# Block-sparse attention, a three-way max layer and routed experts on one core: gate columns accumulated by column groups, and another order of the first steps

**Profile.** How to read it: one execution, slowest core, us unless ns; L and a number is a source line. 1 busy time by engine, 2 the same in 40 slices (tenths; PEclk the granted TensorE clock), 3 DMA queues, 4 the chain that set the end, 5 groups by cost and what they waited for, 6 DMA issues and landing times.

```text
span 456.6 us, 10572 instructions
## 1 busy us (share of the span) xinstructions
PE 436.7 (96%) x3578; PEld 388.9 (85%) x3579; DVE 221.4 (48%) x554; ACT 175.3 (38%) x470; POOL 75.9 (17%) x81
## 2 busy tenths in 40 slices
PE   1799999999999999999999999999999999999994
PEld 1589899999999999999999998788887888877773
DVE  4879843473444244434225666752222222274762
ACT  4778624442433333334222543222222222453641
POOL 0313733330011000000000100211111111111111
PEclk9999999999999999999999999999999999999998
DMA  8999503611311031120015512481111010117400
GB/s 273 352 316 352 168 26 112 221 32 30 122 30 30 30 127 43 27 97 1 0 60 210 219 46 71 142 320 47 46 46 44 25 32 37 41 46 250 161 0 3
DMA packets 22483, 48.34 MB, mean 106 GB/s; under 512 B 3900, under 2 KB 8764, under 8 KB 22448
## 3 DMA queue, kind: packets, MB, share of 16 engines
q1 hardware_dynamic: 20048, 41.62, 26.9%
q0 software_dynamic: 2400, 6.24, 4.1%
HBM read 39.51 MB, written 9.96 MB: 108 GB/s over the span
## 4 chain that ended last, share of the span: by engine, by line
PE 91%; DVE 3%; issue 2%; ACT 2%; DVEq 1%; DMA 1%; POOL 0%; POOLq 0%; SPq 0%
PE bank L739 33%; PE pair L847 14%; PE bank L837 12%; PE bank L760 11%; PE pair L826 4%; PE bank L811 4%; PE pair L612 3%; PE bank L659 3%; PE bank L798 3%; PE bank L644 2%; PE pair L792 1%; DMA k_all<-k_all_dram 1%; DVE probs L1190 1%; ACT probs L960 1%; ACT w_hi L996 1%
## 5 line engine op out<-in xcount | busy, mean ns | idle before, releaser
L739 PE MATMUL bank<-x_hi,w_hi 128*128 128x256 f32 x432 | 125.5, 291 | 0.9 <-DVE x_lo L1214 0.3
L739 PE MATMUL bank<-x_lo,w_hi 128*128 128x256 f32 x432 | 121.9, 282 | 0.0
L739 PE MATMUL bank<-x_hi,w_lo 128*128 128x256 f32 x432 | 121.8, 282 | 0.0
L739 PEld LDWEIGHTS bank<-x_hi,w_hi 128*128 128x128 f32 x432 | 81.7, 189 | 3.8 <-issue 2.2
L739 PEld LDWEIGHTS bank<-x_hi,w_lo 128*128 128x128 f32 x432 | 81.7, 189 | 0.0
L739 PEld LDWEIGHTS bank<-x_lo,w_hi 128*128 128x128 f32 x432 | 81.5, 189 | 0.0
L1705 POOL TENSOR_TENSOR probs<-probs,rowinv 128x480 f32<-128x480 f32 x24 | 25.3, 1056 | 174.6 <-DVE rowinv L1209 174.6
L1431 DVE TENSOR_TENSOR u_lo<-bank,u_hi 128x512 fp32r<-128x512 f32 x28 | 19.3, 691 | 63.6 <-ACT u_hi L1063 63.6
L1746 POOL DMA_INDIRECT rows<-x_rows,index_next x16 | 16.7, 1041 | 174.6 <-DVE index_next L1436 121.4
L1067 ACT ACTIVATE up<-bank 128x512 f32<-128x512 f32 x28 | 16.8, 599 | 72.9 <-PE bank L837 56.1
L1258 DVE TENSOR_TENSOR h_m<-h_a,bank 128x256 f32<-128x256 f32 x36 | 15.1, 420 | 55.8 <-PE bank L739 46.4
(11 more groups left out here) (239 smaller groups left out, 792.6 us busy)
## 6 DMA issues: line engine op xcount, KB each, us to landing
e_raw<-experts_dram SPq DMA_DIRECT2D x24, 512.0 KB, 7.9
v_w<-v_dram SPq DMA_DIRECT2D x24, 192.0 KB, 2.9
w_raw<-ffn_w_dram SPq DMA_DIRECT2D x5, 768.0 KB, 10.7
k_all<-k_all_dram SPq DMA_DIRECT2D x8, 400.0 KB, 4.3
q_t<-q_dram SPq DMA_DIRECT2D x24, 128.0 KB, 3.5
x_rows<-y_rows SPq DMA_DIRECT2D x12, 256.0 KB, 2.9
out_dram<-y_rows SPq DMA_DIRECT2D x12, 256.0 KB, 2.9
v_nat<-v_nat_dram SPq DMA_DIRECT2D x3, 512.0 KB, 6.3
```

Of the source, the lines that this page charges most:

```text
L739: mm = pe.matmul(ring_of(gr, n)[:, 0:GT], w_parts[a][:, f, (w * KD + k) * P:(w * KD + k + 1) * P], x_parts[c][:, gr % XS, k, :], start=i = ...
```

**Starting point.**

| | before |
|---|---|
| median of 3 runs | 459.39 us |
| runs | 459.68, 459.39, 458.14 us |
| the profiled execution | 458.44 us, span 456.6 us |
| busy PE | 436.7 us (96%) |
| busy DVE | 221.4 us (48%) |
| busy ACT | 175.3 us (38%) |
| busy POOL | 75.9 us (17%) |
| share of the chain that ended last: PE | 91% |
| share of that chain: DVE, ACT, DMA | 3%, 2%, 1% |

**Computes.**

```python
def attention(q, k, v):                      # 2 x 8 heads, 768 positions, 64 wide, float32
    block, window = 32, 16
    k_sum = k.reshape(B, H, nb, block, D).max(axis=3)
    v_sum = v.reshape(B, H, nb, block, D).mean(axis=3)
    scores_l = where(abs(i - j) < window, scale * q @ k.T, -1e9)
    scores_s = scale * q @ k_sum.T + log(block)
    a = softmax(concat([scores_l, scores_s]))
    return a @ concat([v, v_sum])

x = attention(q, k, v)                       # as 1536 tokens x 512
h = maximum(maximum(x @ w1, x @ w2), x @ w3) # 768 wide
x = h @ w_out                                # 512 wide

compute = x @ w_skip > 0                     # the gate: 8 experts and one skip column
e = argmax(x @ w_gate)                       # one expert of 8 for each token
y = gate_w * (maximum(x @ w1[e], 0) @ w2[e]) # 512 -> 1024 -> 512
out = x + y where compute, else x
```

**Change tried.** The gate columns: before, four matmuls at a time (one for each quarter of the model width) wrote their partial sums into four strips of 32 partitions, for each half of the 768 rows; after a copy, a matmul with a selection matrix added the strips and turned the result. Now the four quarters are accumulated in place: the six pieces of 128 rows take four column groups of the array (strips of 32 partitions) and two ranges of columns, 24 matmuls in all, and two transposes turn the result. The copies of the transposed down weights are laid out as four full rows instead of eight halves.

The order ahead of step 4: VectorE finds the keys' maximum of pair 1 before the row maximum of step 0, places keys 2 before it inverts the sums of step 0, places the means of pair 0 (ScalarE did), moves the keys of step 4 behind the inversion of step 3 and the keys of step 5 behind all first weights, at the very end. ScalarE places windows 2 before the exponentials of step 0, and splits the first weights' first two thirds earlier. TensorE takes one of the value sums before the scores of step 3, and the values of step 1 before the scores of step 4.

```diff
--- before.py
+++ after.py
@@ -137,7 +137,7 @@
         at["v_all"] = at["top"]
         v_nat = place("v_nat", [P, VT, DM])
         v_all = [place(f"v_all{i}", [P, S], F32, "v_all") for i in range(2)]
-        wo_t = [place(f"wo_t{i}", [P, FHALF], F32, "v_all") for i in range(6)]
+        wo_t = [place(f"wo_t{i}", [P, FF], F32, "v_all") for i in range(3)]
         assert max(at["top"], at["v_all"]) <= ATTENTION + 4 * SET
 
         at["top"] = at["block"] = ATTENTION + 4 * SET
@@ -159,10 +159,9 @@
         h_m = [place(f"h_m{i}", [P, GT]) for i in range(2)]
         ident = place("ident", [P, P])
         gate_w = place("gate_w", [P, KD, 32])
-        gate_sel = place("gate_sel", [P, NG])
         at["early_a"] = at["top"]
-        wo_t += [place(f"wo_t{i}", [P, FHALF]) for i in range(6, 2 * KD)]
-        gate_part = place("gate_part", [P, FHALF])
+        wo_t.append(place("wo_t3", [P, FF]))
+        gate_t = place("gate_t", [P, 2 * P])
         EARLY_END = at["top"]
         logits = place("logits", [P, NT, NL])
         y_rows = [place(f"y_rows{i}", [P, DM]) for i in range(TPG)]
@@ -312,8 +311,9 @@
         ps_vsum = bank[2]
         ps_sums = [bank[1][32 * p:32 * p + NSUM, 0:P] for p in range(PPB)]
         ps_outs = [bank[i][:, 0:GT] for i in (3, 4)]
-        ps_gate_part = bank[4][:, 0:FHALF]
-        ps_gate_rows = bank[4][:, FHALF:FHALF + KF * NG].rearrange("p (k n) -> p k n", k=KF)
+        ps_gate_t = bank[4][:, 0:2 * P]
+        ps_gate_turned = bank[4][:, 2 * P:2 * P + KF * 32]
+        ps_gate_rows = ps_gate_turned.rearrange("p (k n) -> p k n", k=KF)[:, :, 0:NG]
         ps_ring = [bank[i] for i in (6, 7, 1)]
         a_ps_ranks = bank[2][:, 0:(ET + 1) * NE].rearrange("p (t n) -> p t n", t=ET + 1)
         a_ps_found = bank[3][:, 0:2 * EB].rearrange("p (a n) -> p a n", a=2)
@@ -356,7 +356,7 @@
         bank_read = (h_a_done, h_ab_done, h_done)
         h_hi_done, h_lo_done = sem("h_hi_done"), sem("h_lo_done")
         y_done = sem("y_done")
-        wo_t_in, gate_part_done, gate_part_copied = sem("wo_t_in"), sem("gate_part_done"), sem("gate_part_copied")
+        wo_t_in, gate_t_done, gate_t_copied = sem("wo_t_in"), sem("gate_t_done"), sem("gate_t_copied")
         gate_rows_done, gate_rows_hi, gate_rows_lo = sem("gate_rows_done"), sem("gate_rows_hi"), sem("gate_rows_lo")
         y_stored = [sem(f"y_stored{i}") for i in range(TPG)]
         logits_kept = sem("logits_kept")
@@ -507,8 +507,8 @@
 
             def load_turned_out():
                 sp.wait_ge(v_nat_summed, 1)
-                for i in range(2 * KD):
-                    sp.dma_start(wo_t[i][:], dram["wo_t"][i]).then_inc(wo_t_in, 16)
+                for k in range(KD):
+                    sp.dma_start(wo_t[k][:], dram["wo_t"][k]).then_inc(wo_t_in, 16)
 
             def store_rows(gr):
                 for t in range(TPG):
@@ -557,8 +557,7 @@
             load_values(7)
             load_weights(6)
             load_weights(7)
-            for name, t in (("gate_w", gate_w), ("gate_sel", gate_sel)):
-                sp.dma_start(t[:], dram[name]).then_inc(gate_w_in, 16)
+            sp.dma_start(gate_w[:], dram["gate_w"]).then_inc(gate_w_in, 16)
             load_turned_out()
             for name, t in (("upper", upper), ("iota_p", iota_p), ("iota_b", iota_b), ("iota_e", iota_e),
                             ("row1", row1), ("lower8", lower8)):
@@ -683,12 +682,9 @@
                 else:
                     down_unit(gr, n - UPS)
                 if gr == 0 and n == 13:
-                    gate_partial(0)
+                    gate_columns()
                 if gr == 0 and n == 15:
-                    gate_sum(0)
-                    gate_partial(1)
-                if gr == 0 and n == 17:
-                    gate_sum(1)
+                    turn_gate()
 
             def bank_free(gr, n):
 
@@ -700,23 +696,21 @@
                     else:
                         pe.wait_ge(y_done, DOWNS * gr + n - UPS + 1)
 
-            def gate_partial(j):
-
-                if j == 0:
-                    pe.wait_ge(wo_t_in, 2 * KD * 16)
-                    pe.wait_ge(gate_w_in, 2 * 16)
-                for k in range(KD):
-                    mm = pe.matmul(ps_gate_part[32 * k:32 * k + 32, :], gate_w[:, k, :], wo_t[j * KD + k][:],
-                                   start=True, stop=True)
-                mm.then_inc(gate_part_done, 1)
-
-            def gate_sum(j):
-
-                pe.wait_ge(gate_part_copied, j + 1)
-                for c in range(KF // 2):
-                    mm = pe.matmul(ps_gate_rows[:, KF // 2 * j + c, :], gate_part[:, c * P:(c + 1) * P], gate_sel[:],
-                                   start=True, stop=True)
-                mm.then_inc(gate_rows_done, 1)
+            def gate_columns():
+
+                pe.wait_ge(wo_t_in, KD * 16)
+                pe.wait_ge(gate_w_in, 16)
+                for k, f in [(k, f) for fs in (range(4), range(4, KF)) for k in range(KD) for f in fs]:
+                    mm = pe.matmul(ps_gate_t[32 * (f % 4):32 * (f % 4) + 32, f // 4 * P:(f // 4 + 1) * P],
+                                   gate_w[:, k, :], wo_t[k][:, f * P:(f + 1) * P], start=k == 0, stop=k == KD - 1)
+                mm.then_inc(gate_t_done, 1)
+
+            def turn_gate():
+
+                pe.wait_ge(gate_t_copied, 1)
+                pe.transpose(ps_gate_turned[:, 0:P], gate_t[:, 0:P], ident[:])
+                pe.transpose(ps_gate_turned[:, P:P + QT], gate_t[0:QT, P:2 * P], ident[0:QT, 0:QT]
+                             ).then_inc(gate_rows_done, 1)
 
             def weights_split(i):
                 if i >= KF:
@@ -857,14 +851,15 @@
             sum_values(1)
             pe.wait_ge(ident_in, 16)
             turn_probs(0)
+            sum_values(2)
             scores(3)
-            for j in range(2, VT):
+            for j in range(3, VT):
                 sum_values(j)
             turn_probs(1)
             values(0)
             turn_probs(2)
+            values(1)
             scores(4)
-            values(1)
             turn_probs(3)
             values(2)
             values(3)
@@ -995,12 +990,13 @@
                 act.wait_ge(raw_w_in[i], 16)
                 act.copy(high_of(i), raw_of(i)).then_inc(w_hi_done, 1)
 
-            def gate_partial(j):
-                act.wait_ge(gate_part_done, j + 1)
-                act.copy(gate_part[:], ps_gate_part).then_inc(gate_part_copied, 1)
+            def gate_columns():
+                act.wait_ge(gate_t_done, 1)
+                act.copy(gate_t[:, 0:P], ps_gate_t[:, 0:P])
+                act.copy(gate_t[0:QT, P:2 * P], ps_gate_t[0:QT, P:2 * P]).then_inc(gate_t_copied, 1)
 
             def gate_rows_high():
-                act.wait_ge(gate_rows_done, 2)
+                act.wait_ge(gate_rows_done, 1)
                 act.copy(wo_hi[:, :, DM:DM + NG], ps_gate_rows).then_inc(gate_rows_hi, 1)
 
             def turned_probs(g):
@@ -1027,8 +1023,8 @@
 
             def unit(gr, n):
                 f = n // 3
-                if gr == 0 and n in (15, 17):
-                    gate_partial((n - 15) // 2)
+                if gr == 0 and n == 15:
+                    gate_columns()
                 if gr == 0 and n == UPS:
                     gate_rows_high()
                 if n < UPS and n % 3 == 0:
@@ -1079,23 +1075,22 @@
 
             place_windows(0)
             place_windows(1)
+            place_windows(2)
             exps(0)
-            place_windows(2)
             place_windows(3)
             exps(1)
             turned_probs(0)
             exps(2)
             exps(3)
-            place_means(0)
             turned_probs(1)
             place_means(1)
             x_high(0)
+            first_weights_high(0)
             turned_probs(2)
-            first_weights_high(0)
             x_high(1)
+            first_weights_high(1)
             turned_probs(3)
             x_high(2)
-            first_weights_high(1)
             x_high(3)
             exps(4)
             first_weights_high(2)
@@ -1457,13 +1452,14 @@
             key_max(0)
             place_keys(0)
             dve.wait_ge(mask_in[0], 16)
-            mask_max(0)
+            mask_scores(0)
             key_max(1)
+            row_max(0)
             place_keys(1)
             key_max(2)
             mask_scores(1)
+            place_keys(2)
             invert(0)
-            place_keys(2)
             row_max(1)
             key_max(3)
             mask_scores(2)
@@ -1472,22 +1468,22 @@
             invert(1)
             mask_max(3)
             invert(2)
+            place_means(0)
+            place_means(2)
+            invert(3)
             place_keys(4)
-            place_keys(5)
-            invert(3)
-            place_means(2)
             place_means(3)
+            first_weights_low(0)
             x_low(0)
+            x_low(1)
             dve.wait_ge(mask_in[1], 16)
-            mask_scores(4)
-            first_weights_low(0)
-            x_low(1)
```

(8 more changed lines are left out.)

**Estimate beforehand.** The prediction took TensorE, busy without a notable gap from about 25 us, as the bound, so its first unit's delay lasts to the end: 4.1 - 0.4 + 0.3 + 0.6 = 4.6 us, giving 464.0 us, range 461.8 to 466.2.

**After the run.** Run time went up by 1.1%.

| | before | after |
|---|---|---|
| median | 459.31 us (4 runs, 458.14 to 459.68) | 463.61 us (4 runs, 463.39 to 464.12) |
| profiled execution, its span | 458.44, 456.6 us | 463.43, 461.6 us |
| busy PE | 436.7 us | 437.6 us |

The medians are 4.30 us apart, a ratio of 1.0094; the ratio estimated over the runs is 1.0108, with a 95% interval of 1.0089 to 1.0127, which holds the first. The two profiled executions are 5.0 us apart, more than the medians. By the page TensorE is busy only 0.9 us longer in the second, so some 4 of these 5 us are idle time.

The account below looks back on a forecast made before the run.

Parts of the forecast that it names:

- TensorE is busy from about 25 us on, so a delay of its first unit is carried on: TensorE from about 25 us: busy 96% of the span, so any delay of its first up unit reaches the end.
- The first unit starts near 29.3 us, 4.1 later: Ahead of unit 0: keys of step 5 placed from 27.9 us, 0.8, scores 0.64; unit 0 near 29.3, 4.1 later.
- 0.3 us was to be gained in ScalarE's queue by the new order: ScalarE's queue up to the first weights' last third: reordered means and windows gain 0.3 us.
- 0.4 us taken off for small gaps that absorb some of it: Small gaps between 30 and 46 us: may absorb at most 0.5 us of the delay; 0.4 taken off.
- The new gate columns cost 0.3 us more on TensorE: Gate on the path: eight rounds of 0.26 us and two transposes of about 0.15, 2.4 against 2.1, 0.3 more.
- The slow pace after the idle time, counted at 0.6 us, up to 2: TensorE after idling over 4 us before step 5's scores: a returning slow pace costs up to 2 us, 0.6 counted.
- The sum: Whole kernel: 4.1 - 0.4 + 0.3 + 0.6 = 4.6 us slower, so 464.0 us; chance of slower 0.87.

**Why the prediction was right.**

The prediction was 464.0 us, slower, and 463.61 was measured (459.31 before). The main cause is the one that it named: the keys of step 5 are placed at the end of VectorE's list ahead of step 4, while TensorE issues the scores that need them ahead of its first up unit. TensorE stood idle for 4.61 us before those scores, and then worked at half the clock for some 3.5 us. With the placing alone put back, all else changed, the kernel took 458.64 us beside 458.50 for the one before (ratio 1.0004, 0.9990 to 1.0017); with the placing alone moved in the kernel before, it took 464.02 us (ratio 1.0124, 1.0096 to 1.0151).

Step by step:

- **TensorE is busy from about 25 us on, so a delay of its first unit is carried on.** Right in the outcome: ScalarE's copy of the first unit's result comes at 32.60 us instead of 26.94, and the last such copy of the six groups at 267.60 instead of 261.90, 5.7 us apart at both. A busy TensorE (20.3 of the 20.8 us from 25.2 to 46.0 before) is only half of the reason. Up to 38.5 us the chain of the kernel before runs for the most part through ScalarE and VectorE, which make the next weights behind that copy, so these engines were late by the same time.
- **The first unit starts near 29.3 us, 4.1 later.** The chain was right: exponentials of step 4, high part of the last third of the first weights, its low part (1.49 us, as before), keys, scores. The start was 29.79, 4.6 later. The scores, taken at 0.64 us, took 1.08, because they already ran at the slow clock, an effect that had a term of its own; without these 0.44 us the delay is 4.15, against 4.1 predicted. Within it small errors cancel: 0.3 us was to be gained in ScalarE's queue by the new order, and the last third's high part started at 26.02 against 26.12 before, so it was 0.1; in return the keys took 0.72 us until the scores could start, and not 0.8.
- **0.4 us taken off for small gaps that absorb some of it.** Wrong: the distance was 5.66 us at the first copy and 5.70 at the last of the attention and max stages. Between the first unit and 46 us TensorE waited twice for VectorE in the kernel before, 0.33 us until 30.54 and 0.17 until 38.52; in the kernel after it waited 0.33 us until 36.19 and 0.19 until 44.17. The results that it waits for are made behind the first unit, so both waits moved along by 5.65 us and kept their length. A short wait absorbs a delay only where what it waits for is not delayed too.
- **The new gate columns cost 0.3 us more on TensorE.** Too much: 1.87 for the columns and 0.31 for the transposes, 2.18 us, against 2.13 before. The columns were sized by eight rounds of 0.26 us, and a round took 1.87 / 8 = 0.23. With the new gate columns alone, in the kernel before, the kernel took 457.88 us beside 458.50 (ratio 0.9991, 0.9974 to 1.0007), no difference.
- **The slow pace after the idle time, counted at 0.6 us, up to 2.** It came, and cost 1.5 us, more than twice what was counted and inside the bound: 0.44 in the scores and 1.07 from the start of the first unit to its copy (2.81 us, against 1.74 with the idle time filled). The granted clock was 0.50 to 0.51 from 28.7 to 32.3 us, and 1.00 again behind that. With the idle time filled by useless matmuls the clock stayed at 1.00, and the kernel took 462.44 us against 463.61. What the trace before had shown of it was only that the first scores took 1.08 us and later ones 0.64.
- **The sum.** Its terms give 4.6 us, and 4.3 were measured. The agreement is partly luck. By the copies the delay was 5.7 us to the end of the max stage, 1.1 more than the sum, and the measured terms (4.15, nothing absorbed, 0.05 and 1.5) add up to the same 5.7. In the two profiled executions 0.7 of it went in the expert stage, which leaves 5.0, and beside the 19 later runs of the kernel before (median 458.50) the 463.61 us of the change are 5.1 more. At 418.44 us TensorE waited 0.3 us for VectorE before, and not at all after; what made the rest was not tried, and it is within the spread of the kernel before (457.61 to 459.67 us in 19 runs). That spread goes with the clock: the eight of these runs above 458.9 us had a mean granted clock of 0.992 to 0.995, the eleven below it 0.996 to 0.999.

Why the low part of the last third took 1.49 us, when another third took 0.68: in the rows of before and after alike it starts within 0.05 us behind GpSimd's division (26.60 to 27.58 after), on 128 partitions with two inputs from SBUF like it, and the difference of 0.8 us is about the length of that overlap. The kernel before has the opposite case as well, where VectorE starts first on a wider slice of weights:

```profile
49.60 1.73 DVE L1224 TENSOR_TENSOR w_lo<-w_raw,w_hi 128x1536 fp32r<-128x1536 f32 x1
49.77 2.41 POOL L1705 TENSOR_TENSOR probs<-probs,rowinv 128x480 f32<-128x480 f32 x1 [1.57 <-DVE rowinv L1209]
```

Here VectorE keeps the 1.73 to 1.76 us that this operation takes elsewhere, and the division takes 2.41 us instead of 0.99: the one that started second is the one that was long. The page "GPSIMD Engine Reference" of the Trainium skill, section Key points, says that GpSimd shares its SBUF interfaces with VectorE and that instructions of VectorE with two SBUF inputs contend; the trace agrees, but no run here moved the division away, so this is argued and not shown. It matters because it lies in the chain ahead of the keys.

**What to carry to other kernels.**

When an operation moves in one engine's hand-written order, look up who waits for it in the order of the engine that is never idle, and what stands behind that waiter: here a placing of 0.75 us, moved behind work that was done at 28 us, held up a unit that didn't need it, and the change cost 4.3 us. Price such a hole with the slow clock behind it as well: after 4.6 us of nothing to do TensorE lost another 1.5 us by running at half its clock. A change with several parts is best judged part by part: here the gate's new form and the rest of the new order moved nothing that could be measured, and one line moved all.

**What the runs showed of the hardware that was not expected.**

A wait of TensorE of 2.1 us left the clock alone and one of 4.6 us did not. In the kernel before, TensorE was idle from 17.5 to 19.6 us, and the granted clock stayed at 1.00; the next scores, at 20.88 us, took 0.64 us, the full pace. In the kernel after, its last matmuls ended at 24.2 us, and the view by windows shows the fall (stretch, length, busy time and instructions of TensorE's matmuls, its weight loads, VectorE, ScalarE and GpSimd, then the granted clock, the DMA share and GB/s):

```profile
24.20:25.20 1.00, 0.00 (x0) 0.00 (x0) 1.00 (x4) 0.99 (x5) 0.00 (x0) 1.00 0.99 320
25.20:25.70 0.50, 0.00 (x0) 0.00 (x0) 0.50 (x1) 0.50 (x5) 0.00 (x0) 0.72 1.09 377
25.70:28.70 3.00, 0.00 (x0) 0.00 (x0) 2.41 (x6) 0.92 (x4) 0.98 (x1) 0.50 1.06 310
```

By this record the clock fell between 25.2 and 25.7 us, some 1.3 us after the last matmul, sooner than the 2.1 us that were harmless at the other place; no matmul ran between 24.2 and 28.8 us that could confirm the moment. TensorE had been busy 1.50 us of the 2.2 us ahead of this gap (22.0 to 24.2), and 2.48 of the 2.5 us ahead of the harmless one (15.0 to 17.5). So in these two traces the length of the gap alone doesn't tell whether the clock falls; what else decides it was not tried.

The granted clock is shown as 1.00 in the first 15 us of the kernel before, although the score matmuls at 11.90 us took 1.08 us, as long as at the granted 0.50 after the hole. At the beginning of this trace the duration of equal matmuls tells the pace, and the granted clock does not.
